# Reordering ScalarE and VectorE work inside the slots of a software pipeline (attention and two gated layers)

**Profiler page.** The page is one execution under the profiler, slowest core; times in us unless marked ns, Lnnn a source line. Parts: engine busy times, 40 slices in busy tenths (PEclk is TensorE's granted clock), DMA queues, the critical chain, the costliest instruction groups (busy, mean ns, idle before and its releaser), DMA issues.

```text
span 934.0 us, 19468 instructions
## 1 busy us (share of the span) xinstructions
PE 889.9 (95%) x7420; PEld 679.9 (73%) x7420; DVE 678.1 (73%) x1453; ACT 578.7 (62%) x1127; POOL 101.4 (11%) x114
## 2 busy tenths in 40 slices
PE   6689988899989999999999999999999999999997
PEld 4477776677767777777777777777777777777664
DVE  5689879989787778777867787778777866664332
ACT  3698778876566666666666666656565655553342
POOL 1512221101010001010101010101010000000000
PEclk9799999999999999999999999999999999999999
DMA  9992431143423222322232223232313100000001
GB/s 263 289 275 88 119 100 34 42 125 102 103 60 103 57 63 66 91 57 66 63 92 57 72 58 91 57 72 60 91 52 83 47 24 1 4 12 12 1 24 23
DMA packets 159917, 72.39 MB, mean 78 GB/s; under 512 B 93840, under 2 KB 149712, under 8 KB 159824
## 3 DMA queue, kind: packets, MB, share of 16 engines
q1 hardware_dynamic: 159536, 71.14, 28.7%
q10 hardware_dynamic: 288, 0.00, 0.0%
HBM read 53.48 MB, written 17.57 MB: 76 GB/s over the span
## 4 chain that ended last, share of the span: by engine, by line
PE 69%; DVE 17%; issue 5%; ACT 3%; DMA 3%; POOL 1%; SPq 1%; ACTq 0%; DVEq 0%; POOLq 0%
PE psum L819 16%; PE psum L821 15%; PE psum L820 15%; PE psum L917 6%; PE psum L919 6%; PE psum L918 5%; DVE w_lo L1337 4%; DVE temps L1388 2%; PE psum L796 2%; DVE temps L1381 2%; PE psum L747 2%; DVE temps L1400 1%; DMA temps<-moe_w_in 1%; DVE temps L1397 1%; ACT temps L1072 1%
## 5 line engine op out<-in xcount | busy, mean ns | idle before, releaser
L819 PE MATMUL psum<-x_hi,w_hi 128*128 128x256 f16 x576 | 158.1, 274 | 5.6 <-DVE x_lo L1306 2.7
L819 PE MATMUL psum<-g,w_hi 128*128 128x256 f16 x576 | 158.3, 275 | 3.9 <-issue 2.6
L819 PE MATMUL psum<-late,w_hi 128*128 128x256 f16 x576 | 157.0, 273 | 2.2 <-issue 1.4
L821 PE MATMUL psum<-g,w_lo 128*128 128x256 f16 x576 | 158.4, 275 | 0.0
L820 PE MATMUL psum<-g,w_hi 128*128 128x256 f16 x576 | 158.4, 275 | 0.0
L820 PE MATMUL psum<-x_lo,w_hi 128*128 128x256 f16 x576 | 157.6, 274 | 0.0
L821 PE MATMUL psum<-x_hi,w_lo 128*128 128x256 f16 x576 | 157.4, 273 | 0.0
L820 PE MATMUL psum<-late,w_hi 128*128 128x256 f16 x576 | 157.0, 273 | 0.0
L821 PE MATMUL psum<-late,w_lo 128*128 128x256 f16 x576 | 157.0, 273 | 0.0
L1381 DVE SCALAR_TENSOR_TENSOR temps<-temps,small 128x512 f32<-128x512 f32 x72 | 57.5, 799 | 89.8 <-ACT temps L1072 89.8
L917 PE MATMUL psum<-w_hi,late 128*128 128x512 f16 x288 | 109.3, 379 | 4.3 <-DVE late L1418 2.2
(11 more groups left out here) (153 smaller groups left out, 1810.3 us busy)
## 6 DMA issues: line engine op xcount, KB each, us to landing
prob_rows<-prob SPq DMA_DIRECT2D x49, 256.0 KB, 2.0
late<-moe_w_in SPq DMA_DIRECT2D x13, 512.0 KB, 6.6
temps<-prob_rows SPq DMA_DIRECT2D x100, 64.0 KB
probT<-prob_rows SPq DMA_DIRECT2D x96, 64.0 KB
v_in<-v SPq DMA_DIRECT2D x19, 256.0 KB, 4.7
out<-final SPq DMA_DIRECT2D x16, 256.0 KB, 2.1
late<-moe_w_out SPq DMA_DIRECT2D x7, 512.0 KB, 3.8
w_hi<-moe_w_out SPq DMA_DIRECT2D x6, 512.0 KB, 6.5
```

The source lines that it names most:

```text
L819: pe.matmul(out_ap, ws[0], ms[0], start=first, stop=False, skip_group_check=True)
L821: return pe.matmul(out_ap, ws[1], ms[0], start=False, stop=last, skip_group_check=True)
```

**Starting point.**

| what | value |
|---|---|
| time, median of 3 (lowest to highest) | 936.94 us (936.45 to 937.03) |
| the profiled execution: its own time, and its span | 935.82 us, 934.0 us |
| TensorE (PE) busy | 889.9 us, 95% of the span |
| VectorE (DVE) busy | 678.1 us, 73% |
| ScalarE (ACT) busy | 578.7 us, 62% |
| GpSimd (POOL) busy | 101.4 us, 11% |
| the chain that ended last, by engine | PE 69%, DVE 17%, issue 5%, ACT 3%, DMA 3% |

**Reference program.**

```python
# q, k, v: (4, 8, 576, 64) float32; w_in (512, 2048), w_out (2048, 512), two sets of them
scores = scale * q @ k.T + bias            # causal, window of 128, a slope for each head
attn = softmax(scores);  x = attn @ v      # x seen as (2304, 512)
h = x @ w_in                               # first pair of layers
g = (a0 + a1*h + a2*h*h + a3*h**3) / (1 + |b0|*|h| + |b1|*h*h + 1e-6)
y = g @ w_out
h = y @ w_in2                              # second pair
g = where(h > 0, h, exp(min(h, 0)) - 1)
out = g @ w_out2
```

**Modification.** Four things move; no instruction is added or removed. From slot 14 on, ScalarE does `evac1` ahead of the attention exponent in every slot (before, in odd units the exponent was first), and VectorE does `polynomial`, which frees the PSUM bank of the first layer, ahead of the low halves of the weight pieces. In slot 7 (`FS - 1`) `split_x` on ScalarE and `low_x` on VectorE, the high and low half of the last attention output that slot 8 needs, go ahead of the exponent and ahead of `denominator` and `polynomial`. The first tile's `high_y(0)` and `factors_y(0)` move from the end of slot 12 into slot 13: `high_y(0)` behind `evac1` and `high1`, `factors_y(0)` behind `next_queries`. The order and the slots of the pieces change: piece (2, 0) is split in slot 8 instead of 9, slot 14 has one piece instead of two.

```diff
-ORDER += [(2, 0), (3, 0), (3, 1), (3, 2), (3, 3), (3, 7), (2, 1), (3, 4), (2, 2), (3, 5), (2, 3), (3, 6)]
+ORDER += [(2, 0), (3, 0), (3, 1), (3, 2), (3, 3), (3, 7), (2, 1), (2, 2), (3, 4), (3, 5), (3, 6), (2, 3)]
...
-SPLIT_AT += (9, 9, 10, 11, 11, 12, 13, 14, 14, 15, 16, 16) + (17, 18, 19, 20)
+SPLIT_AT += (8, 9, 9, 10, 11, 11, 12, 13, 14, 15, 16, 16) + (17, 18, 19, 20)
...
 # ScalarE, slots 0 to 13
                     evac1(s)
                     if s >= 1:
                         high1(s - 1)
+                    if s == Y_HIGH + 1:
+                        high_y(0)
+                    if s == FS - 1:
+                        split_x()
                     exponent()
-                    split_x()
+                    if s != FS - 1:
+                        split_x()
...
 # ScalarE, slots from 14
                     if s - 1 < STEPS:
                         high1(s - 1)
-                    if u % 2 and u < UNITS:
-                        exponent()
                     if s < STEPS:
                         evac1(s)
-                    if u % 2 == 0 and u < UNITS:
+                    if u < UNITS:
                         exponent()
...
-                if (s - Y_HIGH) % FS == 0 and 0 <= (s - Y_HIGH) // FS < TILES:
+                if (s - Y_HIGH) % FS == 0 and 1 <= (s - Y_HIGH) // FS < TILES:
                     high_y((s - Y_HIGH) // FS)
...
 # VectorE, slots up to 13
                     bias_scores()
+                    if s == FS - 1:
+                        low_x()
                     if s >= 0:
                         next_queries()
+                        if s == Y_FACTORS + 1:
+                            factors_y(0)
                         denominator(s)
...
                         reciprocals()
-                        low_x()
+                        if s != FS - 1:
+                            low_x()
...
 # VectorE, slots from 14
                         denominator(s)
+                        polynomial(s)
                         for w, n in pieces:
                             piece_low(w, n)
-                        polynomial(s)
...
-                if (s - Y_FACTORS) % FS == 0 and 0 <= (s - Y_FACTORS) // FS < TILES - 1:
+                if (s - Y_FACTORS) % FS == 0 and 1 <= (s - Y_FACTORS) // FS < TILES - 1:
                     factors_y((s - Y_FACTORS) // FS)
```

**Forecast.** TensorE's waits between slots 7 and 20 were the winnable time, since TensorE is full from 300 us. Gains of 2.3 + 1.5 + 0.9 + 0.8 = 5.5 us, reaching the end nearly whole, gave 931.4 us, range 928.0 to 935.0.

**After the run.** Faster: a run takes 0.57% less time than it did.

The changed kernel takes 931.01 us (median of 6, 929.68 to 933.73) against 936.75 us for the kernel before (median of 6, 936.06 to 938.0). The ratio is 0.9943, with a 95% interval of 0.9925 to 0.996: 5.3 us less (0.0057 of 936.75), between 3.7 and 7.0.

A forecast was written before the change was run, and what follows sets the result against it.

The forecast's parts named there:

- x of slot 7 ahead: Start of slot 8: TensorE waits 2.5 us for the low half of slot 7's last x; moving both halves ahead takes off 2.3 us.
- y's scale and high half into slot 13: Around slots 12 and 13: TensorE waits 1.9 us for the queries; queries before factors takes most away, 1.5 us.
- polynomial ahead of the pieces, slots 14 and 20: TensorE's polynomial waits: 0.9 us gained in slot 14; of 1.83 us in slot 20, doubtfully about 0.8 us.
- one piece more in slot 8: Slots 8 and 9: VectorE has slack and can take the extra piece; no cost was entered in the sum.
- nothing is won late: From about 290 us on: the change buys nothing, as TensorE is busy 259.43 of 260 us between 300 and 560 us.
- The way to a slower kernel: Slots 15 to 19: low halves 1.4 us later shift reloads; TensorE waits in 18 to 21; about 939 us; slower 0.06.
- a clock that stays up: After 160 us: if fewer gaps also keep the clock up, two or three more us are won, outside the sum.

The follow-up runs named there:

- both early changes: Slot 7's and slot 13's edits together on the kernel before: 0.9952, 4.5 us less; with the reload of piece (2, 7) also left out: 0.9896, 9.8 us less.

**Why the prediction was right in its total and wrong in its terms.**

The time, 931.01 us, was forecast as 931.4, but the terms behind it were not the measured ones. The parts, each alone against the kernel before:

| part | forecast | measured alone |
|---|---|---|
| x of slot 7 ahead | -2.3 us | -2.5 (ratio 0.9973, 0.9964 to 0.9983) |
| y's scale and high half into slot 13 | -1.5 | -1.6 (0.9983, 0.9972 to 0.9994) |
| polynomial ahead of the pieces, slots 14 and 20 | -1.7 | 0.0 (1.000, 0.9991 to 1.0009) |
| evacuation ahead of the exponent in odd units | not priced | -2.8 (0.997, 0.9961 to 0.998) |
| one piece more in slot 8 | 0 | +1.0 (1.0011, 1.0002 to 1.002) |
| sum | -5.5 | -5.9; all together -5.3 (0.9943) |

**The main cause.** The gain of 5.3 us is waiting of TensorE taken away between slots 7 and 22, where it cannot run on alone because VectorE and ScalarE hand it work in every slot. Two parts of about the same size carry it. The first-layer evacuation ahead of the exponent takes 2.8 us off alone: VectorE's waits for the evacuation between 190 and 250 us fall from 4.8 to 1.8 us, and TensorE's waits for VectorE between 190 and 290 us from 3.7 to 1.7. The x that slot 8 needs, put first in slot 7, takes 2.5 us off alone, with slot 8 starting 2.6 us earlier in the trace. Slot 13 adds 1.6 us and the pieces cost 1.0.

**Right: nothing is won late.** Between 300 and 560 us TensorE is busy 259.43 of 260 us before and after, and from slot 24 on the distance between the two traces stays at 2.8 us.

**Right: slot 7.** A wait of 2.5 us of TensorE was read from the trace and valued at 2.3 us; it was worth 2.5. With this change alone slot 9 started 2.6 us earlier as well, so the next slot took nothing back.

**Right in size, for a smaller share of a larger step: slot 13.** The forecast took 1.5 us from TensorE's wait of 1.9 us for the queries. In the trace slot 13's evacuation starts 3.4 us earlier, since ScalarE's wait for the scale of y also goes. But TensorE then waits 2.6 instead of 1.4 us for the second layer's first input, whose low half VectorE still makes last in slot 13; the net is 1.6 us.

**Wrong: the polynomial.** The step that failed was to add 0.9 us of slot 14 and 0.8 us of slot 20, because TensorE was seen waiting for this instruction. With the polynomial's move alone the time is unchanged. In slot 14 the wait of 0.9 us went, but TensorE then waited 0.6 us before an attention product and 0.4 us longer for the next x, and had won nothing by slot 16. In slot 20 the 1.28 us that the pieces are pushed back reach the reload of the next piece, issued 1.4 us later, and the wait in slot 20 grew from 1.83 to 2.61 us. The way to a slower kernel that the prediction had named, a chain of later and later loads of weight pieces, is thus real; in the trace it costs 2.0 us at slot 20, and it did not make the timed kernel slower. In the kernel with all changes that wait is 0.1 us. The earlier evacuations are the likely reason, which was not tested apart.

**Missed: the evacuation.** The prediction priced only the waits of TensorE that it took from rows up to 200 us and from slot 20. TensorE was nearly full between 190 and 250 us (59.0 of 60 us busy, VectorE 52.3), but the waits that it still had, there and just behind, were all for VectorE, and VectorE in turn waited 1.44 us for the evacuation in each of slots 15, 17 and 19. With the evacuation first these three waits were 0.46 us each, TensorE's waits for x (0.2 us) and for the keys (0.7) went, that for the polynomial in slot 20 fell from 1.8 to 1.1 us, and one of those for the second layer's down product went. TensorE was then 1.4 us ahead by slot 19 and 2.8 by slot 23. So the idle time of VectorE was not worth its own length at once; it was worth the waits of TensorE behind it.

**Wrong: slack in slot 8.** VectorE was idle in slots 8 and 9 before, 2.6 us at most at one place, and the forecast took the extra piece as free. That idle time lay behind the column norms, and the piece was put ahead of them; there it also made the next VectorE instruction fall on a GpSimd one and take 1.65 us instead of 0.69. In after TensorE waits 2.1 us for the norms, and the next matmuls run at the lower of the two clock levels (0.21 us apart instead of 0.11, 1.2 instead of 2.4 GHz) for 2.6 us. In the trace with all changes slot 8 starts 1.5 us early and slot 9 1.3 us late.

**Wrong: a clock that stays up.** Stretches with a granted clock of about 0.83 were at 160 to 180 us before, and are at 130 to 140, 160 to 170 and 180 to 190 us in after; each follows a wait of TensorE of 1.9 to 2.6 us. Such a wait is not enough, though: behind the 2.5 us at the start of slot 8 before, the clock stayed at 1.00. Nor would a clock that stays up behind 173 us have won anything. With the polynomial moved alone it did stay up, TensorE was 1.4 us earlier at the start of slot 14, and then it waited 2.7 us instead of 1.4 for the second layer's first input and went on when the kernel before did. The Trainium skill, page "TensorE: Matmul & The Clock Gate", section "What's actually happening", says that the gate passes either half or all of the pulses, by how busy the array has been; the matmuls here agree, with just these two spacings.

**The reload.** I had thought that the reload of the last weight piece, for which ScalarE waits 4.8 us before slot 20, would swallow what the early slots win. Leaving this load out takes 4.6 us off the kernel before. With both early changes made, leaving it out lowers the ratio from 0.9952 to 0.9896. So it is a cost of about 5 us in either kernel, and no large sink for their gain: they are worth 4.5 us with it and 5.2 us without it.

**What stays open.** The sum of the parts (5.9 us) and the whole (5.3 us) agree within their intervals, so whether the parts disturb each other is not settled. With the two late orders changed together the kernel was 3.7 us faster, against 2.8 and 0.0 alone; with that number the sum is 6.8 us. The kernel with all changes except the piece in slot 8 was not tried. Nor is it clear what decides how much of an early gain a single execution keeps at slot 20: slot 7's 2.6 us were gone by slot 24 in its one trace, and 2.5 us were there between the medians. That the trace of before is of a fast execution (935.82 us, against a median of 937.78 beside that kernel) accounts for about 2 us of this difference.

**What to carry to other kernels.**

When TensorE is nearly full but not quite, ask for each of its waits what the engine that it waits for was itself waiting for. VectorE waited 1.44 us for ScalarE in each of three slots; taking 1 us off each of these waits removed or shortened four short waits of TensorE further on, and was worth 2.8 us. Moving one instruction ahead within VectorE's list took away a wait of TensorE of 0.9 us and was worth nothing, since VectorE had as much to do and TensorE met it again one slot later. Idle time of an engine counts as slack only behind the last thing in the slot that somebody waits for: work put ahead of it made the next slot 1.6 us late here, for a piece of 1.28 us. And before an item is moved back, ask what its completion releases: a piece 1.3 us later was a load 1.4 us later.

**What the runs showed of the hardware.**

- A wait of TensorE of 2.1 us was followed by 2.6 us of matmuls at half speed (0.21 us apart instead of 0.11), so that it cost some 1.3 us more than its length. The length of the wait alone does not decide it: in the kernel before, the 2.5 us ahead of 120.77 us left the clock of the next stretch at 1.00:

```profile
120.00:130.00 10.00, 9.23 (x115) 8.32 (x116) 7.49 (x20) 6.12 (x17) 2.23 (x4) 1.00 0.52 130
```

- The same VectorE instruction on two 128x512 operands in SBUF took 0.68 us or 1.65 us. In the trace of before 5 of the 72 took 1.65 us, each started while a GpSimd `tensor_tensor` was running; of the other 67, which took at most 0.69 us, none did. The long one at 125.49 us in after lies over a GpSimd `tensor_tensor` that ran from 124.86 to 126.60 us. The Trainium skill, page "SBUF — State Buffer", section "SBUF: two separate sides", says that VectorE with two SBUF inputs and GpSimd share a pair of ports under an exclusive lock, so that one blocks until the other is done; the trace agrees, the long instruction ending 0.5 us behind the GpSimd one.
- The same load of 512 KB for the last piece reached ScalarE 9.3 to 11.7 us after its issue in the nine traces that have it (before, after and seven experiments). Its issue on the queue spans 0.4 us in the three kernels that have the polynomial first, and 1.8 to 2.3 us in the other six; the cause stays open.
